# Attention and two expert layers in one kernel: order of the attention loop, warming products, and where later experts' weights are staged and rounded

### Which function is being tuned?

```python
# 1. attention with gates, 8 heads of 40, step by step over 768 positions
m_new  = max(f_gate + m, i_gate)
C = exp(f_gate + m - m_new) * C + exp(i_gate - m_new) * outer(v, k)
n = exp(f_gate + m - m_new) * n + exp(i_gate - m_new) * k
y = sigmoid(o_gate) * (C @ q) / max(|n . q|, 1)
# 2. dense layer, 320 -> 2048 -> 320
h = x @ w_in;  g = h * tanh(softplus(h));  x = g @ w_out
# 3. eight experts, 320 -> 1024 -> 320, each token goes to the one of its largest logit
logits = x @ w_gate;  e = argmax(logits)
out = prob(e) * sigmoid(x @ w_output_gate)[e] * (relu(x @ w1[e]) @ w2[e])
```

### Which lines change?

In the attention loop `inside` is cut in two halves by head parity, with `turn_x` of the tile before between them. On DVE `carry` moves ahead of `turn_lo`. On ACT the exponentials of the next tile come ahead of `turn_hi` and `piece_lead`, and a piece is rounded one tile later; POOL subtracts it one tile later. Two thirds of the output gates are loaded after the gate rows, and their sigmoids are made in tile 2, with the table change there. Tile 1 and the first pieces are loaded after the gate rows. More warming products stand in most places.

In the expert stage all experts from 1 on are loaded raw into their slots by SP, as soon as their slot's old expert has been used; ACT rounds all of them and does nothing else; POOL subtracts all but the first three pieces of expert 1, which DVE subtracts. POOL issues 8 gathers, subtracts the rest of experts 1 and 2, issues the other 11, and goes on with expert 3. The copies that ACT made per block are made on DVE.

```diff
-WARM = (0, 1, 1, 0, 1)
-START_WARM = (2, 5, 6, 4)
-WARM_EXPERTS = 8
+WARM = 1
+MORE_WARM = 2
+START_WARM = (4, 1, 2, 4, 2, 8, 3)
+WARM_RANKS, WARM_ROWS, WARM_FIRST = 8, 10, 3
...
 # SP
+            sp.wait_ge(mrow_in, 32)
+            load_tile(1)
             mish_piece(0)
-            load_tile(1)
...
             load_raw(2)
-            expert_loads(RAWS[-1] + 1, range(2, PIECES_PER_EXPERT))
-            for e in range(RAWS[-1] + 2, EXPERTS):
-                expert_loads(e, range(PIECES_PER_EXPERT))
+            sp.wait_ge(tables_done, 1)
+            for e in range(SLOTS, EXPERTS):
+                freed = sp.value_load(ends_tab[0:1, e - SLOTS:e - SLOTS + 1], min_val=1, max_val=BLOCKS)
+                sp.wait_ge(eh_made, 2 * freed)
+                load_raw(e, range(NKC))
+                sp.wait_ge(ey_made, freed)
+                load_raw(e, range(NKC, PIECES_PER_EXPERT))
...
 # GpSimd, attention
+            mask_exps(1)
+            weigh_k(1)
+            for t in range(1, TILES):
+                pool.wait_ge(xtile_done, t)
+                mish_split(t - 1)
+                if t < TILES - 1:
                     mask_exps(t + 1)
                     if (t + 1) % CHUNKS != CHUNKS - 1:
                         weigh_k(t + 1)
+            mish_split(TILES - 1)
...
 # GpSimd, experts
+            def split_raw(e, j):
+                hi, lo, src = raw_piece(e, j)
+                pool.wait_ge(raw_hi, (e - 1) * PIECES_PER_EXPERT + j + 1)
+                pool.tensor_tensor(lo, src, hi.bitcast(F32), ALU.subtract).then_inc(raw_lo, 1)
+            for b in range(8):
+                load_rows(b)
+            for j in range(RAW_DVE, PIECES_PER_EXPERT):
+                split_raw(1, j)
+            for j in range(PIECES_PER_EXPERT):
+                split_raw(2, j)
+            for b in range(8, BLOCKS):
+                load_rows(b)
             for e in range(SLOTS, EXPERTS):
+                for j in range(PIECES_PER_EXPERT):
+                    split_raw(e, j)
...
 # ScalarE
+            load_ogate(0)
+            open_gate(0)
             act.preload_act_table_set("natural_log_exp_and_others")
...
+            act.wait_ge(mrow_in, 32)
+            for c in range(1, 3):
+                load_ogate(c)
...
             exps_of(0)
+            exps_of(1)
             piece_lead(0)
-            exps_of(1)
-            piece_lead(1)
             for t in range(1, TILES):
-                turn_hi(t - 1)
                 if t + 1 < TILES:
                     exps_of(t + 1)
-                    piece_lead(t + 1)
+                turn_hi(t - 1)
+                piece_lead(t)
+                if t == 2:
+                    for c in range(1, 3):
+                        open_gate(c)
+                    act.preload_act_table_set("natural_log_exp_and_others")
...
+            for e in range(2, EXPERTS):
+                for j in range(PIECES_PER_EXPERT):
+                    lead_raw(e, j)
...
 # VectorE, attention
+                if t % CHUNKS != CHUNKS - 1:
+                    carry(t)
                 if t > 0:
                     turn_lo(t - 1)
-                if t % CHUNKS != CHUNKS - 1:
-                    carry(t)
                 outputs(t)
...
 # VectorE, experts
+            def keep_x(b):
+                dve.tensor_copy(xbT[:, 0, :], ps[:, T_PS, 0:NKC * P]).then_inc(xb_hi, 1)
...
+                for k in range(2):
+                    dve.wait_ge(eh_made, 2 * b + 1 + k)
+                    dve.tensor_copy(h_row[:, k * 512:(k + 1) * 512], ps[:, EH_PS + k, :]).then_inc(eh_done, 1)
...
+                for k in range(2):
+                    dve.wait_ge(ht_turned, 2 * b + 1 + k)
+                    dve.tensor_scalar(hT[:, 0, k * 512:(k + 1) * 512], ps[:, EHT_PS + k, :], 0.0, None, ALU.max).then_inc(ht_hi, 1)
...
             row_scales()
-            x_lo(0)
-            for j in range(3):
-                split_raw(1, j)
+            keep_x(0)
+            spread_scales()
+            for j in range(RAW_DVE):
+                split_raw(j)
             keep_scales()
...
 # TensorE, attention
-                inside(t, t % 2)
+                inside(t, t % 2, 0)
+                if t > 0:
+                    turn_x(t - 1)
+                inside(t, t % 2, 1)
...
 # TensorE, experts
+            keep_warm(EY_PS, WARM_RANKS)
             by_rows(TOK_PS, at_blk).then_inc(rows_found, 1)
...
-            keep_warm(EY_PS, WARM_EXPERTS)
+            keep_warm(EY_PS, WARM_ROWS)
             turn_rows(0)
+            keep_warm(EY_PS, WARM_FIRST)
```

More of the change, by code:

```diff
@@ L92, in build_program @@
     wts = at("wts", [P, SLOTS * SLOT], F32R, 0)
-    raw = {e: at(f"raw{e}", [P, HALF], F32, 4 * (e * SLOT + HALF)) for e in RAWS}
+    raw = [at(f"raw{k}", [P, HALF], F32, 4 * (k * SLOT + HALF)) for k in range(SLOTS)]
     W_IN_HI, W_IN_LO = SLOT, SLOT + NKC * FF
@@ L305, in heads, with piece_number, raw_landed, first_piece @@
             return t[:].rearrange("p (h n) -> p h n", h=HEADS)
-        def piece_number(e, j):
-            return MISH_PIECES + (e if e == 0 else e - len(RAWS)) * PIECES_PER_EXPERT + j
+        def piece_number(j):
+            return MISH_PIECES + j
         def raw_piece(e, j):
             a, w = (j * EF, EF) if j < NKC else (NKC * EF + W2_PIECES[j - NKC][0] * DM, W2_PIECES[j - NKC][1] * DM)
[L314 to L319, removed]
+            s = e % SLOTS * SLOT + a
+            return wts[:, s:s + w], wts[:, s + HALF:s + HALF + w], raw[e % SLOTS][:, a:a + w]
+        def raw_landed(e, j):
+            loads = (e if e % SLOTS == 0 else e + SLOTS) // SLOTS
+            return 16 * loads * (P // KC[j][1] if j < NKC else 1)
+        def first_piece(j):
+            src = stage[piece_number(j) % 2]
             if j < NKC:
-                a = s + j * EF
+                a = j * EF
                 return wts[:, a:a + EF], wts[:, a + HALF:a + HALF + EF], src[:]
             c0, cn = W2_PIECES[j - NKC]
-            a, w = s + NKC * EF + c0 * DM, cn * DM
+            a, w = NKC * EF + c0 * DM, cn * DM
             return wts[:, a:a + w], wts[:, a + HALF:a + HALF + w], src[:, 0:w]
@@ L482, in split_piece @@
                 rows = lo.shape[0]
[L483 to L486, removed]
+                pool.wait_ge(piece_hi, n + 1)
                 pool.tensor_tensor(lo[:], src[0:rows], hi[0:rows].bitcast(F32), ALU.subtract).then_inc(piece_lo, 1)
@@ L1213, in to_state, with inside @@
                 mm.then_inc(kv_made, 1)
-            def inside(t, p):
-                pe.wait_ge(prob_done, 2 * t + 2)
-                if not is0(t):
+            def inside(t, p, k):
+                pe.wait_ge(prob_done, 2 * t + 1 + k)
+                if k == 0 and not is0(t):
                     pe.wait_ge(y_summed, t)
-                keep_warm(INTRA_PS, WARM[3])
-                for h in range(HEADS):
-                    mm = pe.matmul(ps[:, INTRA_PS, h * V1:(h + 1) * V1], hcols(prob[p], h % 2 * PAIRS + h // 2, P),
+                for h in range(k, HEADS, 2):
+                    mm = pe.matmul(ps[:, INTRA_PS, h * V1:(h + 1) * V1], hcols(prob[p], k * PAIRS + h // 2, P),
                                    hcols(v1_sb[p], h, V1), start=True, stop=True)
-                mm.then_inc(intra_made, 1)
+                if k == 1:
+                    mm.then_inc(intra_made, 1)
             def turn(src, done, bank=T_PS):
```

194 lines of the change are left out of this document (66 added, 128 removed).

### Where does the old version spend its time?

How to read it: one execution, slowest core, us unless ns; L and a number is a source line. 1 busy time by engine, 2 the same in 40 slices (tenths; PEclk the granted TensorE clock), 3 DMA queues, 4 the chain that set the end, 5 groups by cost and what they waited for, 6 DMA issues and landing times.

```text
span 489.8 us, 9560 instructions
## 1 busy us (share of the span) xinstructions
PE 444.8 (91%) x2924; PEld 408.3 (83%) x2924; DVE 299.5 (61%) x661; ACT 234.7 (48%) x508; POOL 224.0 (46%) x252
## 2 busy tenths in 40 slices
PE   2999999889999999999999956899999999969993
PEld 1588788889999999999999943698998989858882
DVE  4388888799996678667766649674333343332331
ACT  3655555298876567756766663422222232211210
POOL 3576676122121111111111105738898888797501
PEclk9999999999999999999999976899999999998998
DMA  7666664211121000000100493423443454422100
GB/s 245 170 191 175 196 189 119 78 43 46 63 88 42 0 2 15 25 0 0 40 0 0 135 358 93 116 68 84 154 112 125 128 147 114 141 96 99 56 10 1
DMA packets 36211, 46.08 MB, mean 94 GB/s; under 512 B 15596, under 2 KB 29040, under 8 KB 36176
## 3 DMA queue, kind: packets, MB, share of 16 engines
q1 hardware_dynamic: 33396, 38.02, 26.6%
q0 software_dynamic: 1824, 5.09, 3.6%
q10 hardware_dynamic: 956, 2.51, 1.5%
HBM read 41.57 MB, written 5.08 MB: 95 GB/s over the span
## 4 chain that ended last, share of the span: by engine, by line
PE 61%; POOL 13%; DMA 10%; DVE 9%; issue 5%; ACT 1%; SPq 1%; POOLq 0%; DVEq 0%; ACTq 0%
PE ps L1281 14%; PE ps L1283 13%; PE ps L1282 13%; DMA stage<-w 8%; POOL wts L487 8%; PE ps L1222 4%; POOL wts L485 4%; PE ps L1297 2%; PE ps L1295 2%; PE ps L1164 2%; PE ps L1229 2%; PE ps L1322 2%; PE ps L1200 2%; DMA qT_sb<-qT 1%; PE ps L1211 1%
## 5 line engine op out<-in xcount | busy, mean ns | idle before, releaser
L544 POOL TENSOR_SCALAR u_buf<-u_buf 128x384 f32<-128x384 f32 x64 | 33.6, 525 | 152.9 <-ACT u_buf L656 152.9
L487 POOL TENSOR_TENSOR wts<-stage,wts 128x1024 fp32r<-128x1024 f32 (+3 forms) x42 | 92.8, 2210 | 18.4 <-DVE xtile L890 15.9
L1281 PE MATMUL ps<-wts,g_hi 128*128 128x320 f32 x192 | 59.5, 310 | 2.3 <-DVE g_lo L939 2.3
L1283 PE MATMUL ps<-wts,g_lo 128*128 128x320 f32 x192 | 59.3, 309 | 0.0
L1282 PE MATMUL ps<-wts,g_hi 128*128 128x320 f32 x192 | 59.0, 307 | 0.0
L922 DVE SCALAR_TENSOR_TENSOR n_buf<-u_buf 128x384 f32<-128x384 f32 x64 | 35.5, 555 | 37.5 <-POOL u_buf L544 37.5
L656 ACT ACTIVATE u_buf<-ps 128x384 f32<-128x384 f32 x64 | 31.3, 489 | 48.5 <-PE ps L1297 48.5
L754 ACT ACTIVATE hT<-ps 128x512 fp32r<-128x512 f32 x38 | 20.7, 595 | 63.9 <-PE ps L1454 63.9
L1281 PE MATMUL ps<-wts,hT 128*128 x152 | 48.5, 319 | 1.7 <-DVE hT L1119 1.7
L1283 PE MATMUL ps<-wts,hT 128*128 x152 | 47.0, 309 | 0.0
L1282 PE MATMUL ps<-wts,hT 128*128 x152 | 46.9, 309 | 0.0
(11 more groups left out here) (225 smaller groups left out, 1145.3 us busy)
## 6 DMA issues: line engine op xcount, KB each, us to landing
stage<-w SPq DMA_DIRECT2D x12, 512.0 KB
stage<-w SPq DMA_DIRECT2D x12, 480.0 KB
stage<-w SPq DMA_DIRECT2D x12, 256.0 KB
stage<-w_out SPq DMA_DIRECT2D x5, 480.0 KB
stage<-w_in SPq DMA_DIRECT2D x4, 512.0 KB
raw<-w SPq DMA_DIRECT2D x4, 512.0 KB, 5.6
kT_sb<-kT SPq DMA_DIRECT2D x24, 80.0 KB
sig_o<-o_gate ACTq DMA_DIRECT2D x3, 640.0 KB, 6.6
```

The lines of the kernel that those rows point to most:

```text
L487: pool.tensor_tensor(lo[:], src[0:rows], hi[0:rows].bitcast(F32), ALU.subtract).then_inc(piece_lo, 1)
L544: pool.tensor_scalar(u_buf[b][:], u_buf[b][:], E20, 0.0, ALU.min, ALU.max).then_inc(c_done, 1)
L1281: pe.matmul(out, lhs[0], rhs[0], start=first, stop=False)
L1283: return pe.matmul(out, lhs[1], rhs[0], start=False, stop=last)
```

### How fast was the old version?

| | us |
|---|---|
| median of 3 runs | 493.28 (492.49 to 508.27) |
| profiled execution | 491.76 |
| its span, first to last instruction | 489.8 |
| PE busy | 444.8 (91%) |
| DVE busy | 299.5 (61%) |
| ACT busy | 234.7 (48%) |
| POOL busy | 224.0 (46%) |
| mean granted PE clock | 0.972 of full |

### Did it help?

Run time went down by 3.2%.

The changed kernel takes 479.29 us, the median of five runs, against 494.52 us for the kernel before, measured beside it. The ratio is 0.9683, with a 95% interval of 0.9629 to 0.9736, which is 13 to 18 us faster. The forecast of 480.9 us was for a kernel before at 493.28 us, a gain of 12.4.

The account below looks back on a forecast made before the run. The prediction saw no pure PE kernel: PE carried 61% of the waits, with POOL, DMA and DVE in them too. Its terms summed to -12.4 us, from 491.76 to 479.4 profiled, median 480.9; range 473.5 to 487.5.

Parts of the forecast that it names:

- stream of weights: Experts: ScalarE rounds, POOL only subtracts, so all stalls between blocks 1 and 18 go: -9.5 us.
- copies on DVE (tail): Experts: copies moved to DVE are covered except at the end, where four operations run in a row: +0.8 us.
- experts' opening: Blocks 0 to 1: added warming products and an earlier x copy, between 0.5 and 3.4 us gained: -2.0 us.
- start: Kernel start: fewer warming products and earlier q, k and gate rows: -3.0 us.
- attention loop: Attention tiles: PE no longer waits for xtile, but carry waiting for POOL sets 6.4 us a tile: -1.5 us.
- sigmoids in the loop: Attention tile 2: two sigmoids and two table loads, 5.1 us on ScalarE, make later work 2.5 late: +2.4 us.
- hand-over: Attention to middle stage: DVE does turn_lo of tile 10 ahead of the last outputs: +0.4 us.
- 12 to 13: Start: sign that the forecast is right, the first gate spread at 12 to 13 us instead of 15.47.
- Rival (b): Attention gives nothing: tile 1's late loads eat the start (+3.0), loop stays at 6.43 (+1.5); 485.4 us, chance 0.18.
- Next late is PE alone; it recovers nothing, being full: Attention, after the sigmoids: PE, being full, cannot make up the delay, counted as +2.4 us.
- Rival (d): Experts: DVE's hT operations each wait for a POOL subtraction, +44 us, 525 us in all, chance 0.05.
- Rival (c): Experts: weights still late, block 15's stall with its cold products remains (+6.6), 487.5 us, chance 0.12.

Follow-up runs that it names:

- attn_only: Only the attention half of the change (start, loop order, sigmoids in tile 2, warming), experts as in the kernel before: 490.61 us, ratio 0.9948.
- after: The whole change against the kernel before: median 479.29 us, ratio 0.9683; its profiled execution, with the clock at half through most of attention, took 513.87 us.
- half_tail: Changed kernel with POOL's subtraction split in halves and the last block's rectified copies on ScalarE: 521.4 or 519.87 us (not said which of the pair).
- sig_early_half_tail: Changed kernel with all sigmoids at the start, POOL's subtraction halved, last block's rectified copies on ScalarE: 521.4 or 519.87 us (not said which).
- sig_early: Changed kernel with all output gates loaded and opened at the start, no sigmoids in the loop: 479.9 us, ratio 0.9718.
- exp_warm_old: Only the expert half of the change, with the old warming products ahead of the experts (0, 8, 0 instead of 8, 10, 3): 486.25 us, ratio 0.9825.
- pool_rounds: Only the expert half of the change, but POOL rounds the pieces of experts 3 to 7 as before: executions of 495 to 518 us, no ratio.
- after_again: The changed kernel once more, unaltered, to see how often its clock falls: 478.5 us, ratio 0.9694.
- carry_last: Changed kernel with DVE's carry after turn_lo again, as before the change: 517.08 us, ratio 1.0506.
- experts_only: Only the expert half of the change (raw slots, ScalarE rounding, copies on DVE, its warming), attention as before: 481.2 us, ratio 0.9771.
- sig_early_half: Changed kernel with all sigmoids at the start and POOL's subtraction split in two halves of columns: 525.87 us, ratio 1.0589.

### Why the prediction held, and where it did not

The median was forecast at 480.9 and is 479.3; range and sign held. The gain is a little larger than forecast, 13 to 18 us for 12.4. By its own steps, in us, the span of the profiled execution of before against the traces named:

| step | predicted | measured | from |
|---|---|---|---|
| stream of weights | -9.5 | -10.4 | 16 periods, 145.7 to 135.3 |
| copies on DVE (tail) | +0.8 | +0.6 to +2.2 | last period 6.32, then 6.94 to 8.48 |
| experts' opening | -2.0 | -1.5 | 39.33 to 38.18, first period 8.78 to 8.47 |
| start | -3.0 | -3.2 | attn_only: first xtile -4.1, next tile +0.9 (in after -2.95 and +0.23) |
| attention loop | -1.5 | -1.4 | attn_only, tile by tile |
| sigmoids in the loop | +2.4 | +1.7 | 7.98 against 6.26 of its neighbours |
| hand-over | +0.4 | +0.2 | last tile 5.52 to 5.71 |
| sum | -12.4 | -14.0 to -12.4 | spans of after: -14.2 to -12.0 |

*Stream.* No block waits for a subtraction; the last ends at 454.6, in a trace whose middle stage ends 33.5 us later than before's, so at about 421, where 420 was said. But the margin at expert 3 was thinner than the 7 us forecast:

```profile
381.79 20.18 POOL L569 TENSOR_TENSOR wts<-raw,wts 128x1024 fp32r<-128x1024 f32 x9
```

These are expert 3's six subtractions and three of expert 4. Expert 3's end at 394.9, and its first product on PE starts at 397.16: 2.3 us. The eleven gathers ahead of them took 20.8 us, from 360.97, where eleven times 1.25 had been put: six of them wait for a landing, 9.2 us in all. That all 9.5 us went was right, but with less room than the prediction counted. The excess over 9.5 is the plain period, 8.49 where 8.55 stood, some 16 x 0.06 = 1.0.

*Tail.* The mechanism was right (four operations in a row on DVE, 2.57 us, PE waiting 2.3 of them). The term left out that the last back products then run at the lower clock, in eight of the ten traces that have this tail, at twice the predicted cost and more. In half_tail and sig_early_half_tail both parts go together.

*Opening.* The prediction put -3.4 for full clock at block 0 and -0.5 without, and took -2.0 between them. Both ends exist: sig_early, at full clock, has 39.33 - 35.95 = -3.4; exp_warm_old, with the old products, has -0.3, and -0.3 more by its first period. After lies between, but not for the reason given: its first product takes 0.79 us, so the added products did not bring the full clock, and still -1.5 came of it.

*Start.* The rows arrive earlier as argued. The first spread of the gates in after:

```profile
9.18 0.40 ACT L607 ACTIVATE r<-m,m_col 96x128 f32<-96x128 f32 x1
...
10.77 0.73 PE L1156 MATMUL ps<-mrow,selx 44*128 44x512 f32 x2 [0.87 <-DMA mrow<-mhl]
```

It stood at 15.47: 4.7 us earlier, now bounded by the landing of mrow. "12 to 13" was too timid. Rival (b) is there in part: in attn_only ScalarE waits 4.09 us for the first stage buffer, POOL 2.42 behind it, and the second tile is 0.9 longer.

*Loop.* The carry waits for POOL as said: 1.14 for 0.50. The total is right by luck. The prediction's own terms (eight tiles at 0.05, two at 0.35) add up to 1.1 and not to the 1.5 that it took. Its cycle was summed to 6.35 to 6.4 with the whole carry behind POOL's end, while the product ends 0.36 behind it, and the tile is 6.13 to 6.27: ordinary tiles gained 0.2 to 0.3 each. And the tile in the second sequence that before took 5.65 now takes 6.27 (+0.6), which no step had. How the wait works shows where the product starts early in a long subtraction (attn_only):

```profile
22.22 2.36 POOL L489 TENSOR_TENSOR wts<-stage,wts 128x1024 fp32r<-128x1024 f32 x1 [2.42 <-ACT wts L645]
22.59 2.34 DVE L873 TENSOR_TENSOR state<-state,a_all 104x328 f32<-104x328 f32 x1
```

The product of 0.50 us takes 2.34. Started 1.04 us into such a subtraction it takes 1.68, started 1.44 in, 1.27: it ends 0.35 to 0.36 us behind POOL each time, whatever was left. The Trainium skill (SBUF — State Buffer, two separate sides) says that a VectorE operation with two SBUF inputs and a GpSimd operation that reads SBUF exclude each other for the whole instruction. These runs agree, and the products that read PSUM keep their lengths.

*Sigmoids.* ACT's table load takes 1.28 us and the sigmoid starts with no pause (attn_only):

```profile
32.29 1.28 ACT L602 ACT_TABLE_LOAD   x1
33.59 2.43 ACT L602 ACTIVATE sig_o<-sig_o 128x1280 f32<-128x1280 f32 x2
36.03 1.28 ACT L658 ACT_TABLE_LOAD   x1
37.33 2.18 ACT L627 ACTIVATE exp_sb<-ps,gT 128x128 f32<-128x128 f32 x8
```

5.04 us in all, where 5.1 were put; 1.7 instead of 2.4 reach the end, probably as ScalarE had more slack before its next exps. The +5.2 that followed from the Trainium skill (ScalarE: Activation LUTs, what ACT_TABLE_LOAD costs), a drain with every switch, is not there.

This step has the miss of the prediction. "Next late is PE alone; it recovers nothing, being full" leaves out the clock: PE is not full in that tile, and in three of ten executions the clock falls. In the two of them that were traced it is at half from 47 us to the end of the loop, with the last xtile at 125.14 instead of the 90.84 of attn_only. The range holds the median but not these executions. With all counted in, the ten average 488.8 us and the 18 of the kernel before 500.3, a gain of 11.5.

*Rival (d)*, hT on DVE waiting for POOL's subtraction: the 38 differences on hT, which read PSUM and SBUF, last 679 to 692 ns beside a POOL busy 85% of the time. It is out. *Rival (c)*: no wait of PE for weights. pool_rounds shows what it would have looked like.

What stays open: when the clock falls. It fell in 3 of 10 executions of the changed kernel and in none of 10 of attn_only, with the same attention code and the same gap; numbers so small can differ by chance. With less warming it fell in 5 of 5, and with the sigmoids out of the loop in none of 4, but each on another chip than after_again's, with no execution of the changed kernel beside it. carry_last (4 of 4, against 2 of 5 of the changed kernel on its chip) is the only such comparison on one chip.

### What carries over to other kernels?

Count each engine's work per period and ask which one has no idle time left: taking rounding off a loaded engine (POOL) and giving it to an idle one was what removed stalls worth 10 us, and putting it back brought them back. Before moving a step back in one engine's order, look for the queue that waits on it: a later subtraction held SyncE, that held the next tile's loads, and the kernel took 526 us where sig_early took 480 and 2 to 5 us were to be won. A gap of TensorE in a stage of small products is not priced by its own length: look at the granted clock behind it, and at several executions, of the kernel before as well as of the changed one.

### What did the runs show of the hardware?

- In the changed attention loop TensorE at 1.2 GHz stays there for 82 us with PE busy 20.00 of 20 us; it is back at full clock only in the middle stage (the digit 9 from the eleventh slice of the page on). In the old loop it came back within the loop, after 14 us in experts_only and after 34 in pool_rounds.
- The falls in the changed loop stood behind an idle stretch of TensorE, from 0.89 us (after) to 2.01 (sig_early_half), but such a stretch did not always bring one (0.89 in attn_only).
- Warming products into idle banks cost nothing measurable in a tile bounded by VectorE (6.26 and 6.27 us with and without), and 0.4 us in a tile at half clock (11.71 and 11.32).
- A VectorE product of two SBUF operands that starts during a GpSimd subtraction ends 0.35 to 0.37 us after that operation does, whatever remained of it (0.77 to 2.34 us instead of 0.50).
